# The seam between attention and the dense stage: when the first dense weights are loaded, and which engine finishes the last but one block of outputs

### What is the reference?

```python
def reference(**inputs):
    # q, k, v: (2, 8, 768, 64); proj: (64, 6)
    x = attention(q, k, v, proj)      # (2, 8, 768, 64)
    #   score (i, j) counts only where the 6 sign bits of q_i @ proj and k_j @ proj agree
    #   softmax over j (sum + 1e-9), then @ v
    x = x.transpose(0, 2, 1, 3).reshape(1536, 512)
    h = x @ w_in                      # (512, 2048)
    x = (h * clip(h + 3, 0, 6) / 6) @ w_out
    # the two best of 8 experts by x @ w_gate + log1p(exp(x @ w_noise)) * noise
    # out = sum over both of weight * relu(x @ w1[e]) @ w2[e]
    return out                        # (1536, 512)
```

### What was edited?

The first two chunks of w_in and w_out are loaded inside the last pair's loop, behind its first move of outputs. For the last but one block, the sum and the low part move from GpSimd to VectorE, each placed behind one of the first weight splits; the last block stays on GpSimd. ScalarE splits the first chunk of w_out ahead of that block instead of behind it.

```diff
--- before.py
+++ after.py
@@ -499,6 +499,20 @@
                              empty_row[0:OUT_ROWS // 2, 0:DM].rearrange("p (o d) -> p o d", o=1)
                              .to_broadcast([OUT_ROWS // 2, 2, DM])).then_inc(out_zeroed, 16)
 
+            def load_wi(f, i):
+                sp.dma_start(wi_raw[i % 2].rearrange("p c f -> p (c f)"),
+                             w_in[bass.ds(f, 1)].rearrange("o p n -> p (o n)")).then_inc(wi_loaded[i % 2], 16)
+
+            def load_wo(f, i):
+                sp.dma_start(wo_raw[i % 2], w_out[bass.ds(f * P, P), :]).then_inc(wo_loaded[i % 2], 16)
+
+            def first_dense_weights():
+                sp.wait_ge(*placed(1, BODIES))
+                sp.wait_ge(v_split, PAIRS)
+                for f in range(2):
+                    load_wi(f, f)
+                    load_wo(f, f)
+
             def load_all(pair):
                 load(q_raw, q_in, pair, q_loaded)
                 load(k_raw, k_in, pair, k_loaded)
@@ -531,6 +545,8 @@
                         sp.wait_ge(v_split, pair)
                         load(v_raw, v_in, pair, v_loaded)
                     moves(1)
+                    if not onward:
+                        first_dense_weights()
                     if onward:
                         if not (is_first(m) and r == 0):
 
@@ -552,16 +568,6 @@
             over_bodies(sp, body, BODIES - 3)
 
 
-            sp.wait_ge(*placed(1, BODIES))
-            sp.wait_ge(v_split, PAIRS)
-
-            def load_wi(f, i):
-                sp.dma_start(wi_raw[i % 2].rearrange("p c f -> p (c f)"),
-                             w_in[bass.ds(f, 1)].rearrange("o p n -> p (o n)")).then_inc(wi_loaded[i % 2], 16)
-
-            def load_wo(f, i):
-                sp.dma_start(wo_raw[i % 2], w_out[bass.ds(f * P, P), :]).then_inc(wo_loaded[i % 2], 16)
-
             def load_piece(k):
                 e, i = divmod(k, PIECES)
                 if k >= 4:
@@ -575,9 +581,6 @@
                     at = slice(half * ETILES // 2, (half + 1) * ETILES // 2)
                     sp.dma_start(xs[0:TP, at, :], rows[:, at, :]).then_inc(xs_loaded, 16)
 
-            for f in range(2):
-                load_wi(f, f)
-                load_wo(f, f)
             move_o(BODIES - 1, BODY - 6)
             move_o(BODIES - 1, BODY - 3)
 
@@ -778,9 +781,8 @@
                     add_eps(run)
             split_rden(RUNS - 1)
             diagonals(RUNS - 1)
-            for u in (2 * PAIRS - 2, 2 * PAIRS - 1):
-                add_o(u)
-                low_x0(u)
+            add_o(2 * PAIRS - 1)
+            low_x0(2 * PAIRS - 1)
 
             pool.wait_ge(zero_filled, 16 * 2 * BODIES)
             def scatter_rows(t, slots, scattered):
@@ -988,8 +990,8 @@
                 high_turned(UNITS - 1, BODIES - 1, BODY - 1, half)
             copy_o(BODIES - 1, BODY - 6)
             high_wi(0, 0)
+            high_wo(0, 0)
             high_x0(2 * PAIRS - 2)
-            high_wo(0, 0)
             copy_o(BODIES - 1, BODY - 3)
             high_wi(1, 1)
             relu(0, 0)
@@ -1744,8 +1746,22 @@
                     nc.vector.tensor_scalar(te_m[:, :], te_f[:, :], -1.0, None, ALU.add)
                     nc.vector.tensor_scalar(tile_expert[:, :], te_f[:, :], -1.0, None, ALU.add).then_inc(tables_ready, 1)
 
+            def add_o(u):
+                dve.wait_ge(part_moved, 16 * (u + 1))
+                dve.wait_ge(o_moved, 32 * (u + 1))
+                dve.wait_ge(x0_low, u)
+                nc.vector.tensor_tensor(o_sum, o_main[u % 2], o_part[u % 2], ALU.add).then_inc(o_added, 1)
+
+            def low_x0(u):
+                dve.wait_ge(x0_high, u + 1)
+                at = slice(u * HALF, (u + 1) * HALF)
+                nc.vector.tensor_tensor(x0T_l[:, at], o_sum, x0T_h[:, at].bitcast(FP32), ALU.subtract) \
+                    .then_inc(x0_low, 1)
+
             low_wi(0, 0)
+            add_o(2 * PAIRS - 2)
             low_wo(0, 0)
+            low_x0(2 * PAIRS - 2)
             norm_o(BODIES - 1, BODY - 3, 0)
             low_wi(1, 1)
             hard_swish(0, 0)
```

### What did one profiled run look like?

One profiled execution on the slowest core, in us unless ns is written; L12 is line 12 of the kernel. 1 busy time (PEld: TensorE's weight loads), 2 busy tenths in 40 slices (PEclk: granted clock), 3 DMA queues, 4 the chain that ended last, 5 costly groups with the idle time before them and its releaser, 6 DMA issues.

```text
span 884.5 us, 13750 instructions
## 1 busy us (share of the span) xinstructions
PE 826.0 (93%) x4600; PEld 761.5 (86%) x4600; DVE 531.8 (60%) x1083; ACT 436.0 (49%) x829; POOL 287.1 (32%) x369
## 2 busy tenths in 40 slices
PE   3999999999989999999999991699999999999994
PEld 2999999999968888888888871699999999999983
DVE  3899999999955546444645664246455463545520
ACT  1889888888944446434544531234334333343310
POOL 3788778886530000000000053102230413224131
PEclk8999999999999999999999996699999999999997
DMA  7787779776255335323222332655464745546020
GB/s 208 183 233 216 208 197 272 203 215 156 86 181 192 97 97 187 96 86 103 72 96 93 98 143 109 216 166 165 139 203 138 235 148 178 172 149 188 21 78 28
DMA packets 60362, 133.89 MB, mean 151 GB/s; under 512 B 9464, under 2 KB 12792, under 8 KB 60304
## 3 DMA queue, kind: packets, MB, share of 16 engines
q1 hardware_dynamic: 51808, 113.47, 43.7%
q0 software_dynamic: 7680, 18.18, 6.1%
q10 hardware_dynamic: 816, 1.50, 0.7%
HBM read 80.87 MB, written 27.93 MB: 123 GB/s over the span
## 4 chain that ended last, share of the span: by engine, by line
PE 91%; DMA 3%; DVE 2%; issue 1%; ACTq 1%; ACT 1%; POOL 0%; SPq 0%; POOLq 0%; DVEq 0%
PE banks L1092 81%; PE banks L1140 7%; PE banks L1358 1%; PE banks L1345 1%; ACTq L865 1%; DMA xs<-x_sorted 1%; DMA k_lm<-bits 1%; DMA wi_raw<-in_moe_w_in_dram 1%; DMA k_raw<-in_k_dram 0%; PE banks L1260 0%; DMA x_sorted<-x_all,sl_lo 0%; POOL x_sorted L787 0%; DVE probs L1518 0%; PE banks L1309 0%; DVE pT_l L1463 0%
## 5 line engine op out<-in xcount | busy, mean ns | idle before, releaser
L1092 PE MATMUL banks<-xT_h,experts 128*128 128x400 f32 x512 | 144.3, 346 | 1.2 <-DVE xT_l L1463 1.2
L1092 PE MATMUL banks<-hT_h,experts 128*128 128x400 f32 x448 | 120.0, 349 | 0.0
L817 POOL DMA_INDIRECT out_dram<-y_sb,put_at x32 | 41.0, 1282 | 199.2 <-DVE y_sb L1862 148.0
L1518 DVE TENSOR_SCALAR_CACHE_REDUCE probs<-banks 128x768 f32<-128x768 f32 x96 | 91.9, 957 | 22.2 <-PE banks L1092 18.0
L1043 ACT ACTIVATE hT_h<-banks 128x400 fp32r<-128x400 f32 x56 | 28.3, 506 | 151.4 <-PE banks L1092 151.4
L894 ACT CAST pT_h<-banks 128x384 fp32r<-128x384 f32 x192 | 83.3, 485 | 35.3 <-PE banks L1140 35.0
L1463 DVE SCALAR_TENSOR_TENSOR pT_l<-banks,pT_h 128x384 fp32r<-128x384 f32 x192 | 97.1, 547 | 4.0 <-ACT pT_h L894 3.7
L787 POOL DMA_INDIRECT x_sorted<-x_all,sl_lo x12 | 13.0, 1079 | 265.6 <-issue 255.4
L885 ACT ACTIVATE probs<-probs,neg_max 128x768 f32<-128x768 f32 x96 | 91.1, 948 | 16.4 <-DVE probs L1518 15.8
L1092 PEld LDWEIGHTS banks<-xT_h,experts 128*128 128x128 f32 x512 | 96.2, 190 | 1.5 <-DVE xT_l L1463 1.5
L1819 DVE SCALAR_TENSOR_TENSOR hT_l<-banks,hT_h 128x400 fp32r<-128x400 f32 x56 | 32.2, 575 | 105.1 <-ACT hT_h L1043 105.1
(11 more groups left out here) (221 smaller groups left out, 1822.1 us busy)
## 6 DMA issues: line engine op xcount, KB each, us to landing
stage_all<-in_moe_w_dram SPq DMA_DIRECT2D x64, 512.0 KB, 3.9
wi_raw<-in_moe_w_in_dram SPq DMA_DIRECT2D x48, 256.0 KB, 2.9
wo_raw<-in_moe_w_out_dram SPq DMA_DIRECT2D x48, 256.0 KB, 2.7
x_sorted<-empty_row SPq DMA_DIRECT2D x7, 1548.0 KB, 6.6
xs<-x_sorted SPq DMA_DIRECT2D x16, 403.1 KB
k_hh<-k_pair_h SPq DMA_DIRECT2D x28, 192.0 KB
q_raw<-in_q_dram SPq DMA_DIRECT2D x8, 384.0 KB, 5.2
k_raw<-in_k_dram SPq DMA_DIRECT2D x8, 384.0 KB, 5.6
```

What stands on the lines that cost most here:

```text
L817: return nc.gpsimd.indirect_dma_start(out=out, out_offset=bass.IndirectOffsetOnAxis(ap=at, axis=0), in_=src, in_offset=None, bounds_check= ...
L1092: ins = mm(o, lhsT, rhs, start=first and n == 0, stop=last and n == len(pairs) - 1)
L1518: nc.vector.tensor_scalar(probs[i].rearrange("p (h n) -> p h n", h=2), banks[:, g % 2 * 2:g % 2 * 2 + 2, 0:HALF], MASKED, None, ALU.min, A ...
```

### How long did it take before?

| | |
|---|---|
| median of three runs | 886.14 us (885.68 to 887.26) |
| profiled execution, its own time | 886.59 us |
| span of its profile | 884.5 us |
| TensorE matmul busy | 826.0 us, 93% of the span |
| VectorE, ScalarE, GpSimd busy | 531.8, 436.0, 287.1 us |
| chain that ended last | TensorE 91%, DMA 3%, VectorE 2% |
| 225 to 245 us: DMA busy share, TensorE busy, granted clock | 0.13, 19.62 us, 1.00 |
| SyncE's issues at the start of the last pair | one at 223.42 us for 0.48 us, the next at 229.91 us |

### Did it help?

The edit hardly moved the run time (-0.39%).

| | before | changed |
|---|---|---|
| median (lowest to highest), 7 runs each | 886.45 us (885.23 to 888.68) | 882.82 us (882.45 to 884.07) |
| ratio, 95% interval | | 0.9961 (0.9950 to 0.9972) |
| profiled execution, its own time | 886.59 us | 882.45 us |
| span of its profile | 884.5 us | 880.4 us |
| mean granted clock over the span | 0.969 | 0.971 |

The kernel is faster by 3.5 us (886.45 x 0.0039), between 2.5 and 4.4.

A forecast was written before the change was run, and what follows sets the result against it. The prediction took TensorE, busy 93% of the span, to set the end. A wait 2.3 us shorter and 1.7 us from the clock gave 4.0 us; with a little taken off, it forecast 882.4 us, range 881.3 to 884.4.

The forecast's parts named there:

- its own two terms: Between attention and the first dense product: 2.3 us less waiting of TensorE, and another 1.7 us from its clock.
- The wait: TensorE before the first dense matmul: start near 250.95 instead of 253.27 us, 2.3 us less, idle time 0.5 us.
- The mis-sized term: The last but one block's sum on VectorE, after the weights' low half: done by 249.6 us, from 249.05.
- The weights' low half before the sum: VectorE's first step after the normalisation ends at 248.22 us: until 249.05, itself 0.69 us.
- this risk: VectorE may be slower beside GpSimd's work; a little was taken off the gain for it.
- its gain of 4.0: The shorter wait and the kept clock together, 4.0 us, reaching the kernel's end, before a little was taken off.
- The clock: First dense matmuls: no fall from 1.00, nine intervals of 0.41 us become 0.22, another 1.7 us gained.
- earlier pauses of 0.4 to 0.7 us: TensorE's pauses just before the dense stage: they left the clock at 1.00, so no fall was expected.
- Early transfers that hold up the moves of attention outputs: Last pair: VectorE, then TensorE wait over 4 us; about 888 us. Slower in all: chance 0.03, none of its own.
- The clock falling in spite of the shorter wait: First dense matmuls: likeliest lesser outcome, the clock falls all the same, 883.9 us; no chance of its own given.
- Nothing was given back later: After the first dense matmuls: what follows keeps its order with room to spare, so 4.0 us reaches the end.

### Why was the prediction right?

**The cause.** The kernel went from 886.45 to 882.82 us because the seam between attention and the dense stage became 3.51 us shorter, from 10.29 to 6.78 us in the profiled executions. The seam runs from the start of the last attention matmul to the 25th dense matmul, the first one that multiplies by w_out. Of the 3.51 us, 1.88 are a shorter wait of TensorE (3.14 to 1.26 us from the last attention matmul's start to the first dense one's). The other 1.63 us are the clock: the first 24 dense matmuls took 5.52 instead of 7.15 us, since the granted clock stayed at 1.00, where before its mean over 3.8 us had been 0.55. The prediction forecast 882.4 us, 3.7 below the 886.14 us that it knew; 3.5 were measured, by its own two terms.

**The wait.** The prediction said that without the late transfer of weights the chain would run through short steps on VectorE and ScalarE: the normalisation of the last but one block of outputs, the low half of the first weights, the block's sum, its high half and its low half. By that the first dense matmul would start 2.3 us earlier. It started 2.39 us earlier in the profile, but 0.51 of that was there when attention ended; the wait itself shrank by 1.88 us. From the end of the normalisation to the first dense matmul 3.16 us went by, where the prediction had 2.73. The mis-sized term is the sum on VectorE: estimated at 0.55 us, it took 1.18, while GpSimd worked on diag_l, the last of the diagonal matrices by which outputs are normalised, itself in 1.27 instead of 0.83 us. The weights' low half before the sum took 0.80 instead of 0.69; it had begun 0.26 us before GpSimd's diag_h ended. The prediction had named this risk and taken about 0.3 us off its gain of 4.0 for it (886.14 less 4.0 is 882.1, and it forecast 882.4); the wait came out 0.4 us longer than its steps added up to. That the sum's neighbour on GpSimd slowed it was shown twice: with the sum moved behind diag_l it took 0.55 us, and the other weight split, now beside diag_l, took 1.31 instead of 0.68; and with the loads late, so that GpSimd had nothing to do at that moment, the sum took 0.55 us as well. The Trainium skill, "GPSIMD Engine Reference", section 1 (Specifications), says that GpSimd's SBUF interfaces are shared with VectorE and contend with VectorE instructions that have two SBUF inputs. The trace agrees: the instructions that grew, the sum and the two weight splits, have two. VectorE's normalisation, with one input in SBUF and one in PSUM, took 0.55 us beside GpSimd's diag_h, before and after.

**The clock.** The prediction said that an idle time of 0.5 us would leave the clock up and give 1.7 us; it gave 1.63, at an idle time of 0.91. Its ground was thin: it named earlier pauses of 0.4 to 0.7 us, but measured as the 2.81 us are, from the end of one matmul to the start of the next, the pauses from 225 us to the end of attention were of 0.38 us at most. The runs behind it gave the margin: no fall at 0.91 us of idle time, nor at 1.52 in the kernel with the sum moved behind diag_l; a fall at 1.95, 2.81 and 3.87. Each is one profile of one kernel. That this is an effect of the idle time, and not of the operands or the transfers, was shown on the kernel before: with 16 matmuls that nobody reads in the gap, the wait stayed at 3.20 us, the 24 dense matmuls took 5.55 us, and the kernel 885.09 us, 1.3 us less than before (0.4 to 2.1). The Trainium skill, "TensorE: Matmul & The Clock Gate", Part 1, tells of these two levels, 1.2 and 2.4 GHz, set by how busy the engine has been; the trace agrees, with start-to-start times of 0.43 and 0.23 us for the same matmul.

**Both halves were needed.** The change has two halves, the early loads and the change of engines. The prediction summed them as one chain and did not price them alone. With the early loads alone the kernel took 885.1 us: the wait shrank by 0.86 us only, since GpSimd's program does the sum behind its diagonals and needs 1.0 us for each of sum and low half, and an idle 1.95 us was still enough for the clock to fall. With the change of engines alone, and the loads late, it took 888.14 us, slower than before (ratio 1.0016 to 1.0040): the sum then stands behind the split of weights that have not come, and the block's low half behind that of the second transfer, which ends the wait. In the seam the early loads alone change 10.29 us by -0.83, the engines alone by +0.91, and both together by -3.51.

**The rivals.** Early transfers that hold up the moves of attention outputs were to cost more than 4 us. They cost nothing that shows: from 19.42 to 250.13 us attention takes 230.71 us before, and from 19.04 to 249.62 it takes 230.58 after; the four issues take 2 us of a pause of 6 us in the queue. The clock falling in spite of the shorter wait, which would have given 883.9 us, did not happen at 0.91 us of idle time, though it did at 1.95 with the early loads alone.

**Nothing was given back later.** From the first product by w_out to the last long run of matmuls, before and after differ by 0.12 us of 579. Over all six profiles this stretch takes 578.69 to 579.86 us, so 0.12 us says that no large part of the gain was given back, and no more. TensorE is the limit there (it is busy for 93% of the whole span), so a seam that ends earlier moves the end by about as much.

### What carries over to other kernels?

At a seam between two stages, price an idle time of the matmul engine twice: once for itself, and once for the slow clock that can follow it, here 1.88 and 1.63 us. Where a wait can't be shortened, matmuls that nobody reads can fill it: here 16 of them took 1.3 us off the kernel. Follow the whole chain before moving one link: loads that come early help only as far as the next engine's program order lets them, and work placed behind data that comes late gets slower. When a link moves from one engine to another, look at what the first engine still does at that moment.

### What did the runs show that was not expected?

- When VectorE and GpSimd both work on two SBUF inputs, it is the instruction that starts second that gets longer in these rows. GpSimd's diag_l began while VectorE split weights and took 1.27 instead of 0.83 us; VectorE's sum of 128x384 began while diag_l ran and took 1.18 us instead of 0.55. Later in the changed kernel GpSimd's low half of the last block ran from 256.44 to 257.56 us, 1.12 us where its median before is 1.02, having begun in the last 0.23 us of another split on VectorE; VectorE's split of weights began beside it at 256.91 and ended at 258.10, after 1.19 us instead of 0.69. Each long instruction of VectorE ended 0.42 to 0.55 us after GpSimd's. This looks like waiting for a turn and not like sharing, but no run was made to tell the two apart.
- The clock can fall after work has begun again. With the early loads alone TensorE was idle for 1.95 us, ran five matmuls from 251.98 us at full clock, and the matmuls were slow only from 253.22 us to about 256.9. In the kernel before, where the first dense matmul started at 253.27 us, the granted clock was still 1.00 until 253.30. Only with the change of engines alone, after 3.87 us, was it low (0.53 over 253.00 to 253.30 us) when the dense work began. An idle time of 1.52 us in another kernel brought no fall at all.
- The start of attention differs by over 1 us from one profile to the next (18.42 to 19.64 us over six kernels that do the same up to there). The stretch from the first product by w_out to the last long run of matmuls differs by as much (578.69 to 579.86 us), while attention itself takes 230.58 to 230.71 us in all six. Differences of this size between two profiles should be read between instants inside them, near the change, and not from their spans.
